# Gated feed-forward kernel on one core: down product with w2 stationary, y turned back by VectorE and transfers

## The chip, the cores and the metric

The kernel runs on one core of one Trainium2 chip. The time is device microseconds of that core, as the median of several executions; the trace comes from one profiled execution. TensorE (PE) multiplies, VectorE (DVE) and ScalarE (ACT) work elementwise, and SyncE (SP) issues nearly all transfers (DMAs).

## The reference

```python
def _attn_ref(x, weight_gen):            # x (4, 4096, 192), weight_gen (4, 4096, 8, 7)
    w = softmax of weight_gen over its last axis (7 taps)
    x_pad = six zero rows ahead of each batch, then x
    out[b, s, h, g] = sum over k of w[b, s, h, k] * x_pad[b, s + k, h, g]    # 8 heads of 24
    return out                           # (4, 4096, 192)

def _moe_ref(x, w_gate, w_val, w_out):   # x (16384, 192), d_ff = 1536
    gate = 1.0 / (1.0 + np.exp(-(x @ w_gate)))
    val = x @ w_val
    return gate * val @ w_out            # (16384, 192), float32
```

The result of the first is the x of the second.

## The kernel before, in words

The 16384 tokens are cut so that partition p holds 128 consecutive ones (SPAN = 128). A tile is TI = 4 of them in each partition, so N = 512 tokens; there are 32 tiles, in 16 pairs. Of a tile, i is its place in the pair (0 or 1), and j or k % 12 the chunk of 128 of the 1536 hidden channels (FC = 12). A tile and a chunk together are a unit: 384 units in all.

For each unit TensorE first makes the up product: gate and value, each as five products of 512 columns (`up_half`, L790 to L807, issue at L805) into one of three PSUM banks `up_ps`. Each operand is split in a rounded part and a rest (hi and lo), which is why there are five. ScalarE applies the sigmoid (L405), VectorE multiplies (`hidden`, L591), ScalarE rounds (`hidden_hi`, L410), VectorE forms the rest (`hidden_lo`, L595). Two units later TensorE makes the down product (`down`, L826 to L845). It takes the 512 tokens in four blocks of 128. For each block, h is the stationary operand and w2 the moving one: h_hi against w2's hi and lo parts side by side (384 columns, L835), then h_lo against the hi part (192 columns, L838). Each block has a PSUM bank of its own, so `y_ps` has the tokens on its partitions and takes four banks. In the program order of TensorE stand up(k + 2) and then down(k).

After the last chunk of a tile ScalarE copies the four banks to SBUF in two halves (`copy_y`, L412 to L421), VectorE adds the two halves of each row (`add_y`, L629, at j = ADD_AT = 3 of the next tile), and SP stores y in one transfer (`store`, L303 to L306, issue at L305). TensorE may not begin the next tile's blocks before `y_copied`.

The other work of VectorE is written out by hand, unit by unit, in the `fill_...` functions: the convolution of the next tile (L221, L237), the softmax, and from tile 5 on the 32x32 block transposes of the result (`flip`, L551, L554, at j = 5). SP turns each of those into 24 transfers (`shuffle`, L308 to L323, issues at L315 and L321), which put the blocks in their places. ScalarE takes them up at j = 9 and 10 (L385, L388), VectorE forms their rest (L561, L565), and TensorE needs both for the next tile's first product. SP works its list in order: in `pair_steps` (L325) each of its waits holds up everything behind it.

The last tile is stored block by block (`copy_last_y` L423, the adds at L769, two transfers at L360).

## Time and profile before

| | us |
|---|---|
| median of 3 runs (1350.54 to 1352.28) | 1351.62 |
| the profiled execution's own time | 1351.07 |
| its span in the trace | 1349.3 |
| TensorE matmul, busy | 1335.5 (99%) |
| TensorE weight loads, busy | 1166.6 (86%) |
| VectorE, busy | 1019.8 (76%) |
| ScalarE, busy | 599.6 (44%) |

The busy time of matmuls overlaps itself: a row of 512 columns is drawn as about 0.39 us long while the next one starts 0.23 us later. The distance between two starts is what a product costs in a row of products. Loads of the stationary operand (PEld) overlap the matmuls ahead of them.

### The profile page before, as it was taken

The numbers are of one execution on the slowest core, as the hardware profiler recorded it, in microseconds if no ns is written. First come the engines' busy times: TensorE is split into PE (matmuls) and PEld (weight loads), VectorE is DVE, ScalarE is ACT, GpSimd is POOL, SyncE is SP. The second block draws the span as 40 slices with busy tenths as digits, with TensorE's granted clock in tenths as the row PEclk, the third lists the DMA queues.
The fourth block names the chain that finished last, engine by engine and source line by source line (L and its number), as shares of the span: only waits on it lengthen the run. The fifth ranks groups of instructions, "written<-read, shape, count | busy, mean of one in ns | idle before, by whom it ended". The sixth has DMA issues, their size and how long they took to land.

```text
span 1349.3 us, 20173 instructions
## 1 busy us (share of the span) xinstructions
PE 1335.5 (99%) x6992; PEld 1166.6 (86%) x6992; DVE 1019.8 (76%) x1472; ACT 599.6 (44%) x959; POOL 0.7 (0%) x6
## 2 busy tenths in 40 slices
PE   7999999999999999999999999999999999999998
PEld 6888888888888888888888888888888888888887
DVE  7878877777777778777787777777777787777843
ACT  4534454353543535444444444444444454344443
POOL 0000000000000000000000000000000000000000
PEclk9999999999999999999999999999999999999999
DMA  6110011201112111121011111111120111111000
GB/s 183 66 42 23 38 45 45 60 22 47 54 41 59 37 35 54 39 59 53 21 54 48 48 53 27 51 47 47 53 59 21 47 56 41 53 23 48 19 12 24
DMA packets 109188, 62.40 MB, mean 46 GB/s; under 512 B 95088, under 2 KB 99952, under 8 KB 109164
## 3 DMA queue, kind: packets, MB, share of 16 engines
q1 hardware_dynamic: 109066, 61.80, 16.1%
q10 hardware_dynamic: 98, 0.30, 0.1%
q8 instruction: 14, 0.23, 0.1%
q14 instruction: 10, 0.08, 0.0%
HBM read 38.84 MB, written 12.58 MB: 38 GB/s over the span
## 4 chain that ended last, share of the span: by engine, by line
PE 98%; DVE 1%; ACT 1%; DMA 0%; issue 0%; DVEq 0%
PE up_ps L805 66%; PE y_ps L835 21%; PE y_ps L838 10%; PE turn_ps L853 0%; PE up_ps L859 0%; DMA gen<-in_weight_gen_dram 0%; DVE hid L591 0%; DVE h_lo L595 0%; ACT h_hi L410 0%; DVE acc L221 0%; ACT sig L405 0%; ACT L405 0%; PE turn_ps L786 0%; DVE a_lo L571 0%; ACT w_parts L438 0%
## 5 line engine op out<-in xcount | busy, mean ns | idle before, releaser
L591 DVE TENSOR_TENSOR hid<-up_ps,sig 128x512 f32<-128x512 f32 x384 | 265.6, 692 | 266.0 <-PE up_ps L805 110.5
L835 PE MATMUL y_ps<-w_parts,h_hi 128*128 128x384 f32 x1536 | 456.4, 353 | 0.0
L410 ACT CAST h_hi<-hid 128x512 fp32r<-128x512 f32 x384 | 238.6, 621 | 446.7 <-DVE hid L591 436.7
L838 PE MATMUL y_ps<-w_parts,h_lo 128*128 128x192 f32 x1536 | 385.1, 251 | 0.0
L405 ACT ACTIVATE sig<-up_ps 128x512 f32<-128x512 f32 x384 | 229.6, 598 | 250.1 <-PE up_ps L805 249.9
L805 PE MATMUL up_ps<-a_hi,w_hi 128*128 128x512 f32 x768 | 310.3, 404 | 0.5 <-ACT a_hi L393 0.3
L838 PEld LDWEIGHTS y_ps<-w_parts,h_lo 128*128 128x128 f32 x1536 | 292.1, 190 | 16.4
L805 PE MATMUL up_ps<-a_rem,w_hi 128*128 128x512 f32 x768 | 304.0, 396 | 0.0
L835 PEld LDWEIGHTS y_ps<-w_parts,h_hi 128*128 128x128 f32 x1536 | 288.4, 188 | 17.0 <-DVE h_lo L595 0.2
L805 PE MATMUL up_ps<-a_hi,w_lo 128*128 128x512 f32 x768 | 302.3, 394 | 0.0
L805 PE MATMUL up_ps<-a_lo,w_hi 128*128 128x512 f32 x768 | 301.6, 393 | 0.0
L595 DVE TENSOR_TENSOR h_lo<-hid,h_hi 128x512 fp32r<-128x512 f32 x384 | 264.5, 689 | 48.8 <-ACT h_hi L410 45.2
L805 PE MATMUL up_ps<-a_rem,w_lo 128*128 128x512 f32 x768 | 299.5, 390 | 0.0
L221 DVE TENSOR_TENSOR tap_x<-x_in,taps 128x768 f32<-128x768 f32 x191 | 181.5, 951 | 0.5 <-PE up_ps L859 0.5
L805 PEld LDWEIGHTS up_ps<-a_rem,w_hi 128*128 128x128 f32 x768 | 143.9, 187 | 34.4 <-DVE a_rem L576 0.2
L805 PEld LDWEIGHTS up_ps<-a_rem,w_lo 128*128 128x128 f32 x768 | 144.3, 188 | 33.6
L805 PEld LDWEIGHTS up_ps<-a_lo,w_hi 128*128 128x128 f32 x768 | 144.3, 188 | 32.2
L805 PEld LDWEIGHTS up_ps<-a_hi,w_hi 128*128 128x128 f32 x768 | 143.9, 187 | 19.5 <-ACT sig L405 1.1
L805 PEld LDWEIGHTS up_ps<-a_hi,w_lo 128*128 128x128 f32 x768 | 145.4, 189 | 14.5
L237 DVE TENSOR_TENSOR acc<-acc,tap_x 128x768 f32<-128x768 f32 x155 | 147.3, 950 | 0.0
L420 ACT COPY y_parts<-y_ps 128x768 f32<-128x768 f32 x62 | 49.9, 805 | 33.4 <-PE y_ps L838 33.4
L221 DVE TENSOR_TENSOR acc<-x_in,taps 128x768 f32<-128x768 f32 x33 | 31.3, 949 | 0.1
(52 smaller groups left out, 328.5 us busy)
## 6 DMA issues: line engine op xcount, KB each, us to landing
x_in<-in_x_dram SPq DMA_DIRECT2D x30, 960.0 KB, 4.7
out_dram<-y SPq DMA_DIRECT2D x31, 384.0 KB, 2.3
turned_main<-flip_main SPq DMA_DIRECT2D x432, 16.0 KB, 1.8
gen<-in_weight_gen_dram SPq DMA_DIRECT2D x16, 224.0 KB, 4.6
turned_rem<-flip_rem SPq DMA_DIRECT2D x216, 16.0 KB, 1.8
w_raw<-in_moe_w_out_dram SPq DMA_DIRECT2D x2, 576.0 KB, 5.6
x_in<-in_x_dram SPq DMA_DIRECT2D x2, 384.0 KB, 3.6
w_raw<-in_moe_w_gate_dram SPq DMA_DIRECT2D x6, 128.0 KB, 5.0
```

The costliest lines, as they stand in the source:

```text
L221: return eng.tensor_tensor(dst[:].rearrange("p i (h g) -> p i h g", h=H), heads, weights.unsqueeze(3).to_broadcast([P, TI, H, G]), ALU.mult)
L237: return eng.tensor_tensor(dst[:], acc[:, :, cols], tap[:, :, cols], ALU.add)
L405: act.activation(sig[k % 2][:], gate_ps(k)[:], ACT.Sigmoid).then_inc(sig_done, 1)
L410: act.copy(h_hi[k % HB][:], hid[k % 2][:]).then_inc(h_hi_done, 1)
L420: act.copy(y_parts[:, 2 * half:2 * half + 2].rearrange("p i a d -> p i (a d)"), y_ps[:, 2 * half:2 * half + 2, 0:2 * D]).then_inc(y_copied, 1)
L591: dve.tensor_tensor(hid[k % 2][:], val_ps(k)[:], sig[k % 2][:], ALU.mult).then_inc(hid_done, 1)
L595: dve.tensor_tensor(h_lo[k % HB][:], hid[k % 2][:], h_hi[k % HB][:].bitcast(F32), ALU.subtract).then_inc(h_lo_done, 1)
L805: mm = pe.matmul(ps[:], w, a[:], start=(n == 0), stop=(n == 4))
L835: pe.matmul(y_ps[:, b, 0:2 * D], h_hi[k % HB][:, cols], w2_parts[:, j].rearrange("p a d -> p (a d)"), start=(j == 0), stop=False, skip_gro ...
L838: mm = pe.matmul(y_ps[:, b, 0:D], h_lo[k % HB][:, cols], w2_parts[:, j, 0], start=False, stop=(j == FC - 1), skip_group_check=True)
```

## The change

The down product swaps its operands: w2 is stationary, h moves. A product then has the 128 output channels on the partitions and all 512 tokens as columns. The 192 output channels are the main 128 and the 64 others (rem). For the main ones there are three products: w2 hi and w2 lo against h_hi, w2 hi against h_lo. For the others one stationary operand holds the hi and the lo part side by side (64 + 64), so two products do, one against h_hi and one against h_lo. That is five products of 512 columns in place of four of 384 and four of 192. A tile takes two PSUM banks (main, rem), and the two tiles of a pair have banks of their own.

y now stands turned, channels on partitions. For each tile VectorE transposes the main bank in 32x32 blocks at j = 3 of the next tile, adds the two halves of the rem bank at j = 6 (ScalarE has copied the lower one, 64 rows, to SBUF) and transposes the sum at j = 7. SP then stores the blocks to their places in 16 + 8 transfers of 16 KB, in runs of 32 numbers. In `pair_steps` a store now stands behind the shuffle and the load of x. The last tile is copied to SBUF by VectorE and ScalarE, turned by TensorE in eight transposes, copied or added again, and stored in one transfer.

```diff
-        w2_parts = sb("w2_parts", [P, FC, 2, D], F32R)
+        w2_parts = sb("w2_parts", [P, FC, 3, P], F32R)
+    Y_AT = (ADD_AT, 6, 7)
+    TILE_STORED = 16 * (MAIN_DMAS + REM_DMAS)
+        def y_bank(i, rem):
+            return y_ps[:, 2 * i + rem]
+        def w2_place(part):
+            return [(slice(0, P), w2_parts[:, :, part]), (slice(P, D), w2_parts[:, :, 2, part * REM:(part + 1) * REM])]
...
-            def store(pair, i):
-                sp.wait_ge(y_done, 2 * pair + i + 1)
-                sp.dma_start(out_rows[:, bass.ds((2 * pair + i) * TI * D, TI * D)],
-                             y[i][:].rearrange("p i d -> p (i d)")).then_inc(stored[i], 16)
+            def store(pair, i, rem):
+
+                back, landed = (back_rem, y_rem_back) if rem else (back_main, y_main_back)
+                sp.wait_ge(landed, 2 * pair + i + 1)
+                rows = out_rows[:, bass.ds((2 * pair + i) * TI * D, TI * D)].rearrange("(c r) (b d) -> r c b d", r=BLK, b=TI)
+                for q in range((REM if rem else P) // BLK):
+                    for c in range(P // BLK):
+                        sp.dma_start(rows[:, c, :, rem * P + q * BLK:rem * P + (q + 1) * BLK],
+                                     back[i][q * BLK:(q + 1) * BLK].rearrange("r (b c d) -> r c b d", b=TI, d=BLK)[:, c])\
+                            .then_inc(stored[i], 16)
...
-                store(pair - 1, 1)
                 shuffle(pair, 1)
                 if there(1):
                     load_x(pair, 1)
-                store(pair, 0)
+                store(pair - 1, 1, 0)
+                store(pair - 1, 1, 1)
...
+                store(pair, 0, 0)
+                store(pair, 0, 1)
...
+            def copy_y(pair, i):
 
                 t = 2 * pair + i
...
+                act.wait_ge(y_part_done, FC * (t + 1))
+                wait(act, y_added, t)
+                act.copy(y_low[:], y_bank(i, 1)[REM:P]).then_inc(y_copied, 1)
...
-                act.copy(w2_parts[:, chunks, 0], w2_raw[:, chunks]).then_inc(w2_hi_done, 1)
+                for cols, place in w2_place(0):
+                    act.copy(place[:, chunks], w2_raw[:, chunks, cols]).then_inc(w2_hi_done, 1)
...
-            def add_y(pair, i):
-
-                dve.wait_ge(y_copied, 4 * pair + 2 * (i + 1))
-                wait(dve, stored[i], 16 * pair)
-                dve.tensor_tensor(y[i][:], y_parts[:, :, 0], y_parts[:, :, 1], ALU.add).then_inc(y_done, 1)
+            def y_back(pair, i, step):
+
+                t = 2 * pair + i
+                if step == 0:
+                    dve.wait_ge(y_part_done, FC * (t + 1))
+                    wait(dve, stored[i], TILE_STORED * pair)
+                    dve.transpose(back_main[i][:], y_bank(i, 0)).then_inc(y_main_back, 1)
+                elif step == 1:
+                    dve.wait_ge(y_copied, t + 1)
+                    dve.tensor_tensor(y_rem[:], y_bank(i, 1)[0:REM], y_low[:], ALU.add).then_inc(y_added, 1)
+                else:
+                    dve.wait_ge(y_added, t + 1)
+                    dve.transpose(back_rem[i][:], y_rem[:]).then_inc(y_rem_back, 1)
...
-                for b in range(TI):
-                    if j == 0 and b % 2 == 0:
-                        wait(pe, y_copied, 2 * (t - 1) + b // 2 + 1)
-                    cols = slice(b * P, (b + 1) * P)
-                    pe.matmul(y_ps[:, b, 0:2 * D], h_hi[k % HB][:, cols],
-                              w2_parts[:, j].rearrange("p a d -> p (a d)"),
-                              start=(j == 0), stop=False, skip_group_check=True)
-                    mm = pe.matmul(y_ps[:, b, 0:D], h_lo[k % HB][:, cols], w2_parts[:, j, 0],
-                                   start=False, stop=(j == FC - 1), skip_group_check=True)
...
+                hi, lo = h_hi[k % HB], h_lo[k % HB]
+                for rem, part, h in ((0, 0, hi), (0, 1, hi), (1, 2, hi), (0, 0, lo), (1, 2, lo)):
+                    mm = pe.matmul(y_bank(i, rem), w2_parts[:, j, part], h[:],
+                                   start=(j == 0 and h is hi and part != 1), stop=(j == FC - 1 and h is lo))
+                mm.then_inc(y_part_done, 1)
...
+            pe.wait_ge(y_last_copied, 2)
+            for rem, bank in ((1, up_ps[0]), (0, turn_ps)):
+                for b in range(TI):
+                    mm = pe.transpose(bank[:, b * P:(b + 1) * P], y_last_t[rem][:, b * P:(b + 1) * P], ident[:])
+                mm.then_inc(y_last_turned, 1)
```

On TensorE, a unit in the middle of a tile, from the last product of up to the next up. Before (up at L805, down at L835 and L838):

```order
L805 MATMUL up_ps<-a_rem,w_lo 128x512
L835 MATMUL y_ps<-w_parts,h_hi 128x384
L838 MATMUL y_ps<-w_parts,h_lo 128x192
L835 MATMUL y_ps<-w_parts,h_hi 128x384
L838 MATMUL y_ps<-w_parts,h_lo 128x192
L835 MATMUL y_ps<-w_parts,h_hi 128x384
L838 MATMUL y_ps<-w_parts,h_lo 128x192
L835 MATMUL y_ps<-w_parts,h_hi 128x384
L838 MATMUL y_ps<-w_parts,h_lo 128x192
L805 MATMUL up_ps<-a_hi,w_hi 128x512
```

The same place now (up stands at L834, down at L865):

```order
L834 MATMUL up_ps<-a_rem,w_hi 128x512
L834 MATMUL up_ps<-a_rem,w_lo 128x512
L865 MATMUL y_ps<-h_hi,w_parts 128x512 x3
L865 MATMUL y_ps<-h_lo,w_parts 128x512 x2
L834 MATMUL up_ps<-a_hi,w_hi 128x512
```

Eight products have become five, all of 512 columns; the order of up and down is the same.

On VectorE, unit j = 3 of an odd tile in the steady loop (hid is the product with the sigmoid, h_lo its rest, attn_main the next tile's convolution). Before:

```order
L595 TENSOR_TENSOR h_lo<-hid,h_hi 128x512
L627 ISA
L174 REGISTER_ALU
L629 TENSOR_TENSOR y<-y_parts 128x768
L588 REGISTER_ALU
L591 TENSOR_TENSOR hid<-up_ps,sig 128x512
```

The same place now:

```order
L614 TENSOR_TENSOR h_lo<-hid,h_hi 128x512
L649 REGISTER_ALU
L183 REGISTER_ALU
L651 STREAM_TRANSPOSE back_main<-y_ps 128x512
L607 REGISTER_ALU
L610 TENSOR_TENSOR hid<-up_ps,sig 128x512
```

The add of y has become a transpose in its place. Units j = 6 and 7 of the same tile, before (top and expo belong to the softmax):

```order
L591 TENSOR_TENSOR hid<-up_ps,sig 128x512
L499 ISA
L501 TENSOR_REDUCE top<-gen 128x64
L595 TENSOR_TENSOR h_lo<-hid,h_hi 128x512
L588 REGISTER_ALU
L591 TENSOR_TENSOR hid<-up_ps,sig 128x512
L507 TENSOR_TENSOR expo<-gen,top 128x448
L595 TENSOR_TENSOR h_lo<-hid,h_hi 128x512
```

The same units now:

```order
L610 TENSOR_TENSOR hid<-up_ps,sig 128x512
L654 TENSOR_TENSOR y_rem<-y_ps,y_low 64x512
L614 TENSOR_TENSOR h_lo<-hid,h_hi 128x512
L518 ISA
L520 TENSOR_REDUCE top<-gen 128x64
L607 REGISTER_ALU
L610 TENSOR_TENSOR hid<-up_ps,sig 128x512
L657 STREAM_TRANSPOSE back_rem<-y_rem 64x512
L614 TENSOR_TENSOR h_lo<-hid,h_hi 128x512
L526 TENSOR_TENSOR expo<-gen,top 128x448
```

An add at j = 6 and a transpose at j = 7 are new; each stands ahead of the unit's h_lo, and the softmax step that stood there has moved behind it.

## Rows read from the trace of the kernel before

**Rows 1.** The page's parts 1 and 2: busy us (share) xinstructions; granted clock in 40 slices.
```profile
PE 1335.5 (99%) x6992; PEld 1166.6 (86%) x6992; DVE 1019.8 (76%) x1472; ACT 599.6 (44%) x959; POOL 0.7 (0%) x6
PEclk9999999999999999999999999999999999999999
```
**Rows 2.** The chain that ended last, shares of the span by engine.
```profile
PE 98%; DVE 1%; ACT 1%; DMA 0%; issue 0%; DVEq 0%
```
**Rows 3.** Waits of TensorE: us in total, times, longest us.
```profile
PE turn_ps L853 <- DVE acc L221: 8.7, 1, 8.7
PE turn_ps L786 <- DVE a_lo L571: 0.4, 2, 0.2
PE up_ps L805 <- ACT sig L405: 0.2, 1, 0.2
```
**Rows 4.** Timeline of TensorE, two far units: start us, us, engine, line, operation.
```profile
187.77 0.41 PE L805 MATMUL up_ps<-a_hi,w_hi 128*128 128x512 f32 x1
188.02 0.39 PE L805 MATMUL up_ps<-a_hi,w_lo 128*128 128x512 f32 x1
...
188.72 0.39 PE L805 MATMUL up_ps<-a_rem,w_lo 128*128 128x512 f32 x1
188.94 0.39 PE L805 MATMUL up_ps<-a_hi,w_hi 128*128 128x512 f32 x1
...
190.10 0.33 PE L835 MATMUL y_ps<-w_parts,h_hi 128*128 128x384 f32 x1
190.27 0.25 PE L838 MATMUL y_ps<-w_parts,h_lo 128*128 128x192 f32 x1
190.36 0.36 PE L835 MATMUL y_ps<-w_parts,h_hi 128*128 128x384 f32 x1
...
191.21 0.41 PE L805 MATMUL up_ps<-a_hi,w_hi 128*128 128x512 f32 x1
...
1270.02 0.41 PE L805 MATMUL up_ps<-a_hi,w_hi 128*128 128x512 f32 x1
```
**Rows 5.** Timeline of the weight loads in a down product.
```profile
603.88 0.19 PEld L835 LDWEIGHTS y_ps<-w_parts,h_hi 128*128 128x128 f32 x1
603.98 0.19 PEld L838 LDWEIGHTS y_ps<-w_parts,h_lo 128*128 128x128 f32 x1
```
**Rows 6.** Groups of instructions with shapes kept apart: busy us, mean ns, idle before.
```profile
L629 DVE TENSOR_TENSOR y<-y_parts 128x768 f32<-128x768 f32 x31 | 29.5, 952 | 0.0
L551 DVE STREAM_TRANSPOSE flip_main<-attn_main 128x512 f32<-128x512 f32 x27 | 18.9, 702 | 0.0
L565 DVE TENSOR_TENSOR a_rem<-turned_rem,a_rem 64x512 fp32r<-64x512 f32 x27 | 18.5, 685 | 1.8 <-ACT a_rem L388 1.0
L393 ACT CAST a_hi<-turn_ps 128x512 fp32r<-128x512 f32 x5 | 2.9, 581 | 3.6 <-PE turn_ps L853 3.6
```
**Rows 7.** Timeline of VectorE, unit j = 7 of a steady tile.
```profile
624.64 0.69 DVE L591 TENSOR_TENSOR hid<-up_ps,sig 128x512 f32<-128x512 f32 x1 [0.91 <-ACT sig L405]
```
**Rows 8.** Timeline of SP's queue (SPq), one steady tile and the next.
```profile
619.08 10.28 SPq L315 DMA_DIRECT2D turned_main<-flip_main  x16
629.49 5.17 SPq L321 DMA_DIRECT2D turned_rem<-flip_rem  x8
634.96 0.34 SPq L300 DMA_DIRECT2D x_in<-in_x_dram  x1
...
660.44 10.28 SPq L315 DMA_DIRECT2D turned_main<-flip_main  x16
```
**Rows 9.** Timeline of ScalarE at the start.
```profile
17.72 1.16 ACT L438 CAST w_parts<-w_raw 128x1152 fp32r<-128x1152 f32 x1
```
**Rows 10.** Timelines: the last products and store, and four transposes of TensorE.
```profile
52.37 0.60 PE L783 MATMUL turn_ps<-ident,attn_main 128*128 128x128 f32 x4
...
1344.80 0.25 PE L838 MATMUL y_ps<-w_parts,h_lo 128*128 128x192 f32 x1
1345.30 0.86 SPq L360 DMA_DIRECT2D out_dram<-y  x2
```

More of the change, by code:

```diff
@@ L345, in _ @@
             load_gen(2)
-            store(0, 0)
+            store(0, 0, 0)
+            store(0, 0, 1)
             load_x(1, 0)
-            store(0, 1)
+            store(0, 1, 0)
+            store(0, 1, 1)
             load_gen(3)
             load_x(1, 1)
-            store(1, 0)
+            store(1, 0, 0)
+            store(1, 0, 1)
             load_x(2, 0)
@@ L357, in _ @@
                 pair_steps(pair)
-            for half in range(2):
-                sp.wait_ge(y_tail_done, 2 * (half + 1))
-                sp.dma_start(out_rows[:, (SPAN - TI + 2 * half) * D:(SPAN - TI + 2 * half + 2) * D],
-                             y[1][:, 2 * half:2 * half + 2].rearrange("p i d -> p (i d)")).then_inc(stored[1], 16)
-            sp.wait_ge(stored[0], 16 * PAIRS)
-            sp.wait_ge(stored[1], 16 * (PAIRS + 1))
+            sp.wait_ge(y_last_done, 2)
+            sp.dma_start(out_rows[:, (SPAN - TI) * D:], y_last[:].rearrange("p i d -> p (i d)")).then_inc(stored[1], 16)
+            sp.wait_ge(stored[0], TILE_STORED * PAIRS)
+            sp.wait_ge(stored[1], TILE_STORED * (PAIRS - 1) + 16)
         @block.gpsimd
@@ L470, in tiles @@
                         exp(pair + 1)
-                    if k % FC == 1 and there:
-                        copy_y(pair, k // FC - 1, 0)
                     if there:
@@ L674, in fill_second @@
                     yield "conv next", n
-                if j == ADD_AT:
-                    yield "add", i
+                if j in Y_AT:
+                    yield "y", Y_AT.index(j)
                 if i == 0:
@@ L736, in tiles @@
                                 w2_parts_lo(step)
-                            elif what == "add":
-                                add_y(pair - 1 + i, 1 - i)
+                            elif what == "y":
+                                y_back(pair - 1 + i, 1 - i, step)
                             elif what == "maximum":
@@ L765, in _ @@
             tiles(PAIRS - 1, True)
-            dve.wait_ge(stored[1], 16 * (PAIRS - 1))
-            for b in range(TI):
-                dve.wait_ge(y_block_copied, b + 1)
-                dve.tensor_tensor(y[1][:, b], y_ps[:, b, 0:D], y_parts[:, b, 1], ALU.add).then_inc(y_tail_done, 1)
+            dve.wait_ge(y_part_done, FC * TILES)
+            dve.tensor_copy(y_last_t[0][:], y_bank(1, 0)).then_inc(y_last_copied, 1)
+            dve.wait_ge(y_last_low, 1)
+            dve.tensor_tensor(y_last[:, :, P:D], up_ps[0][:].rearrange("p (b d) -> p b d", b=TI)[:, :, 0:REM],
+                              y_last_part[:], ALU.add).then_inc(y_last_done, 1)
         @block.tensor
```

69 lines of the change are left out of this document (33 added, 36 removed).

## The prediction

> **What bounds the kernel now.** I read the page first for the engine that is full. Matmuls are busy 99% of the span, VectorE 76%, ScalarE 44%, and the granted clock of TensorE is at its upper level, 2.4 GHz, in all forty slices [rows 1]. The chain of waits says the same from the other side: 98% of what ended last is TensorE [rows 2]. Then I asked for TensorE's own waits: 8.7 us once at the start, and after that the longest is 0.2 us [rows 3]. So TensorE never waits in the body. The time is the number of units times what a unit costs on TensorE, and the whole question is how long eight products of 384 and 192 columns take beside five of 512.
>
> Busy time can't answer it, since rows of matmuls overlap. The timeline does, by the distances between starts [rows 4]. The first gate product of a unit starts at 187.77, that of the next unit at 191.21, and that of a unit 314 units later at 1270.02: (1270.02 - 187.77) / 314 = 3.4467 us a unit. Within the unit, from the second gate product (188.02) to the first down product (190.10) lie nine distances of 512-column products: 2.08 / 9 = 0.2311 us each. What is left, 3.4467 - 2.08 = 1.367 us, are the unit's other nine distances, eight of down and the first of gate. All 371 units that no transpose disturbs show these distances within 0.01, and the mean of the nine is again 0.2311.
>
> How down's 1.11 us (190.10 to 191.21) comes about: 512 columns at 2.4 GHz are 0.2133 us, so a long product pays 0.018 beyond its columns. The down pair of 384 and 192 has 0.240 us of columns; the last three take 190.36 to 191.21, 0.283 each, with a surplus of 0.043, or 0.022 a product. Behind a 192-column product the next start comes late, and the first gate product of the next unit (0.25 instead of 0.231 to its successor) pays that too.
>
> **The change part by part.** *Down, in the body.* A unit loses its eight starts and gets five of 512 columns, which makes it fifteen equal products: 15 x 0.2311 = 3.467 us. That includes the gain of the first gate distance, 0.02. Against 3.4467 this is 0.0205 us more a unit, and x 384 = 7.9 us more. In columns: 2560 in place of 2304, 0.107 us more; against it three products fewer and no short ones, 0.086 less. The bounds of a 512-column distance: 0.224 (mean of 188.72 to 188.94, the one row where the bank changes inside up) and, as no row bounds it from above, as far on the other side, 0.238. For five such, against 5 x 0.2311, that is 0.036 us a unit less or more, 13.6 us either way. I take the mean of nine, as short and long distances alternate in up and cancel.
>
> *Waits of TensorE.* Before, the next tile's first blocks waited for ScalarE's copies; there was no wait to remove [rows 3]. Now the tiles alternate between banks and the wait is for an add a whole tile old. Nothing is gained or lost.
>
> *VectorE.* It loses an add of 0.95 a tile, and gets a transpose of 512 columns, an add and a second transpose over 64 partitions [rows 6]. A 64-partition instruction costs what one of 128 does (0.685), so this is 0.70 + 0.69 + 0.70 = 2.09, less 0.95: 1.14 us a tile of 41.4. The trace shows no transpose out of PSUM; the same columns from SBUF are 0.70, the 768-column add is 0.95, so I take 0.70 and hold 0.6 and 1.0 as ends. At j = 3 the unit becomes shorter. At j = 7 VectorE sat idle 0.91 us ahead of hid alone [rows 7], and h_lo is used by TensorE two units, 6.9 us, after its hid. What hides it is this lead; gone it would be 1.14 a tile, 36 us. In tiles 1 to 3, where two convolution steps stand beside a new instruction, VectorE runs late by some tenths for two units and no turn by TensorE is reached early enough to notice. Cost: 0, at most 1.
>
> *ScalarE.* Two copies of 0.8 a tile become one of about 0.6. It isn't on the path: 0.
>
> *SP and the transfers.* Each tile's store was one issue; now it is 24. The shuffle's 24 took 619.08 to 634.66, 0.64 us each [rows 8]. With the load of x (to 635.3) the stores, issued behind it, take 15.6 us and end at 650.9. The next shuffle began at 660.44, when its flip was done. So SP is 9.5 us early. The back buffers are used again only two tiles later. Behind the waiting stores stand the next shuffle, the load of x and that of gen; only the shuffle is urgent. Cost 0 as long as an issue stays under (660.4 - 635.3) / 24 = 1.05 us. The stored runs shrink from 3 KB to 128 bytes of DRAM.
>
> The Trainium skill (DMA: Bandwidth & Descriptors, Specifications) says that transfers need runs of 512 bytes or more for line rate, and that smaller ones are read, modified and written. No row of this trace shows a 128-byte run into DRAM; the rule speaks for the rival on SP below, and would make it dearer.
>
> *Start.* The w2 rounding on ScalarE, one instruction of 1.16 us [rows 9], becomes two over the same elements. A second instruction of ScalarE costs some 0.15 beyond its elements (1152 in 1.16, 512 in 0.58 [rows 6], which leaves 0.12 fixed). Behind it comes the first sigmoid, on which TensorE waited 0.2 already [rows 3]: +0.15 us.
>
> *End.* Before: the last product started at 1344.80, SP's two issues ran 1345.30 to 1346.16, and the span closed 3.14 later, at 1349.3 [rows 1, 10]: 4.5 us from the last start. Now, one behind the other: the last product 0.39 [rows 4], VectorE's copy 0.69, four transposes 0.60 (the other four lie beside what follows) [rows 10], ScalarE's copy of 256 columns (0.4, between nothing and 0.58) and of 512 (0.58) [rows 6], the issue 0.34 [rows 8], the same 3.14, and about 0.2 for four handovers: 6.3 us. The last down itself starts its last product 4 x 0.231 = 0.92 after its first, not 1.13. Together 6.3 - 4.5 - 0.2 = +1.6 us, with ends 1 and 3.
>
> **The sum.** 7.9 + 0.15 + 1.6 = 9.7 us. On the profiled execution's own 1351.07 (span 1349.3 and 1.8 around it) it gives 1360.8. The median of the runs is 0.55 above that execution, so 1361.3; I say 1361.
>
> **The rivals.**
>
> *Bank changes are cheap (no change).* In up five products in a row go to one bank. In the new down four of the five distances go from one bank to another. If each took the 0.224 seen at the one change inside up, down and what follows it would be 4 x 0.224 + 0.231 = 1.127, the unit 3.438, 0.0085 less than before: -3.3 us, and with the ends +1.75, 1350. For: that row. Against: the change from up to down (the last value product to 190.10) is 0.231, and the short distance stands right behind one of 0.235. Chance 0.12.
>
> *TensorE is held by its weight loads (faster).* Loads are busy 86% [rows 1], 0.19 us each, 18 a unit, 3.4 of the 3.45 us. If they were the limit, a unit of 15 would take 15/18: 2.87 us, and the time would be some 220 us less, 1131. A half-way case, where only the 0.018 surplus of a product goes away behind w2, is 5 x 0.018 x 384 = 35 us less, 1327. Against: in down two loads of 0.19 start 0.10 apart [rows 5], so the drawn length is not what a load occupies, and up's loads leave room each time. Chance of any of it 0.05.
>
> The Trainium skill (Perfetto Trace Analysis, Identifying the Most-Contended Engine) bids one judge TensorE by the busy share of LDWEIGHTS and not by that of matmuls. Taken alone it favours this change, which drops three loads in eighteen; the overlapping loads of this trace show that the share is no measure of room here.
>
> *SP falls behind (slower still).* If a store's issue or landing takes much longer than the shuffle's, each shuffle starts late. The shuffle's last part lands about when ScalarE wants it, and TensorE could do without it for under 2 us more. At 1.3 us an issue SP would be 24 x 1.3 - 25.1 = 6.1 us late each tile, 4 of them seen by TensorE, x 27 tiles: 110 us, about 1470. It decides from 1.05 us an issue. For: a cold issue took 1.8 us once; against: 0.64 in every steady one of the same shape. Chance 0.04.
>
> *The y buffers hold VectorE.* The transpose at j = 3 waits for the stores of two tiles ago. These end 10 us ahead of the next flip, more than 30 ahead of that wait. I give it no chance of its own.
>
> **How the numbers follow.** The forecast has 0.79, bank changes 0.12, loads 0.05, SP 0.04. The likeliest case alone reaches from 1355 (distances of 0.229) to 1367 (0.233 and a longer end). To hold 8 in 10 with a part of the bank case I go down to 1352. About 0.2%, 2.7 us, is what a measurement of this kernel can tell from no change: 1349 to 1354.3. Faster: the loads and a third of the bank case, 0.08. Same: the rest of the bank case and the lowest edge of my own, 0.11. Slower: 0.81.
>
> **What would show it.** In the changed trace: fifteen distances of 0.231 in a unit and a period of 3.467; 3.45 or less refutes the main term. TensorE's waits stay under 1 us in the body. Three new instructions a tile on VectorE of about 0.7 each. SP's stores end 9 us ahead of the next shuffle, 0.64 each. From the last down product to the end some 6.3 us. The prediction is wrong if distances at bank changes differ from those within a bank, if TensorE waits for h_lo or for the turned attention, or if the granted clock leaves its upper level, since the array now streams 3% more columns.

## The result and the profile after

| | before | after |
|---|---|---|
| median of 4 runs, us | 1351.66 | 1336.64 (1336.49 to 1336.98) |
| span in the trace, us | 1349.3 | 1334.7 |
| a unit on TensorE, us | 3.4467 | 3.4000 |
| distance of two up products, us | 0.2311 | 0.2267 |
| distance of two down products, us | 0.09 to 0.20 | 0.2267 |

The ratio of after to before is 0.9891, with an interval of 0.9879 to 0.9904: 1.1% faster. The forecast was 1361, slower, with a range of 1352 to 1367. Sign and range both missed.

The page of after, its parts 1 to 4 (busy us, share, instructions; granted clock; DMA packets; the queue's share of 16 engines; the chain that ended last):

```profile
PE 1320.1 (99%) x5848; PEld 1091.8 (82%) x5848; DVE 1048.1 (79%) x1534; ACT 578.0 (43%) x929; POOL 0.7 (0%) x6
...
PEclk9999999999999999999999999999999999999999
...
DMA packets 211718, 62.45 MB, mean 47 GB/s; under 512 B 201712, under 2 KB 206320, under 8 KB 211692
...
q1 hardware_dynamic: 211594, 61.84, 20.0%
...
PE 96%; SPq 1%; DVE 1%; ACT 1%; issue 1%; DMA 0%; ACTq 0%; DVEq 0%
```

What [rows 1, 2] showed still holds: TensorE is full, it ends the chain, and its clock is at 2.4 GHz in every slice. TensorE's waits in after (us in total, times, longest):

```profile
PE turn_ps L875 <- DVE acc L238: 8.7, 1, 8.7
PE up_ps L925 <- DVE y_last_t L795: 0.8, 1, 0.8
PE up_ps L834 <- DVE a_rem L584: 0.7, 1, 0.7
```

The 8.7 at the start was there before [rows 3], and the second belongs to the new end. The gain is not in waits; it is in the distances. The timeline of TensorE in after, one unit (start us, us drawn, operation, how many in the row):

```profile
601.49 0.39 PE L834 MATMUL up_ps<-a_hi,w_hi 128*128 128x512 f32 x1
601.71 0.39 PE L834 MATMUL up_ps<-a_hi,w_lo 128*128 128x512 f32 x1
...
603.75 0.84 PE L865 MATMUL y_ps<-h_hi,w_parts 128*128 128x512 f32 x3
604.43 0.62 PE L865 MATMUL y_ps<-h_lo,w_parts 128*128 128x512 f32 x2
604.89 0.39 PE L834 MATMUL up_ps<-a_hi,w_hi 128*128 128x512 f32 x1
```

From 601.49 to 604.89 are 3.40 us for fifteen products. Ten of them are the *unchanged* up products: 601.49 to 603.75, 2.26 us. Before, the same ten took 2.33 (187.77 to 190.10 in [rows 4]). As means over the units that nothing disturbs (ns; each number is the distance from one product to the next, the sums are those of the unrounded means):

```
before  up   253.3 229.2 233.3 235.8 224.2 230.8 235.8 228.3 232.5 230.8   sum 2334.2
        down 170.8  88.3 197.5  87.5 195.8  85.8 198.3  88.3               sum 1112.5
after   up   all ten between 226.5 and 226.8                               sum 2266.5
        down all five between 226.5 and 226.8                              sum 1133.5
```

So the edited product itself became 21 ns a unit dearer, x 384 = +8.1 us. The up product, which nobody touched, became 68 ns cheaper, x 384 = -26.0 us. Together -17.9.

The rest of the balance, from the two traces: the first down product starts at 24.82 in place of 24.40, +0.4; the first units and those around transposes, +0.6; a wait behind the steady loop with the unit after it, +1.0 (below); the end +1.3. Sum -14.6, which is the difference of the spans.

### The profile page after: what moved, and what is told of

Its sections match the earlier page's. It is cut to its first block, busy times and chain, and to the rows that moved or that the text cites. A ratio compares the mean times of both kernels' runs of the same rounds, so it can differ in the third digit from the quotient of the medians.

```text
span 1334.7 us, 19596 instructions
## 1 busy us (share of the span) xinstructions
PE 1320.1 (99%) x5848; PEld 1091.8 (82%) x5848; DVE 1048.1 (79%) x1534; ACT 578.0 (43%) x929; POOL 0.7 (0%) x6
## 2 busy tenths in 40 slices
DMA packets 211718, 62.45 MB, mean 47 GB/s; under 512 B 201712, under 2 KB 206320, under 8 KB 211692
## 4 chain that ended last, share of the span: by engine, by line
PE 96%; SPq 1%; DVE 1%; ACT 1%; issue 1%; DMA 0%; ACTq 0%; DVEq 0%
PE up_ps L834 63%; PE y_ps L865 32%; SPq L338 1%; PE turn_ps L875 0%; DMA x_in<-in_x_dram 0%; SPq L344 0%; PE up_ps L881 0%; DVE hid L610 0%; DVE h_lo L614 0%; ACT h_hi L436 0%; DVE acc L238 0%; DMA turned_rem<-flip_rem 0%; ACT sig L431 0%; ACT L431 0%; ACT L458 0%
## 5 line engine op out<-in xcount | busy, mean ns | idle before, releaser
L865 PE MATMUL y_ps<-h_hi,w_parts 128*128 128x512 f32 x1152 | 324.3, 390 | 0.0
L834 PE MATMUL up_ps<-a_hi,w_hi 128*128 128x512 f32 x768 | 299.4, 390 | 1.3 <-DVE a_rem L584 0.7
L834 PE MATMUL up_ps<-a_hi,w_lo 128*128 128x512 f32 x768 | 298.8, 389 | 0.0
L834 PE MATMUL up_ps<-a_rem,w_lo 128*128 128x512 f32 x768 | 298.8, 389 | 0.0
L834 PE MATMUL up_ps<-a_rem,w_hi 128*128 128x512 f32 x768 | 298.8, 389 | 0.0
L834 PE MATMUL up_ps<-a_lo,w_hi 128*128 128x512 f32 x768 | 298.6, 389 | 0.0
L865 PEld LDWEIGHTS y_ps<-h_hi,w_parts 128*128 128x128 f32 x1152 | 215.7, 188 | 44.8 <-DVE h_lo L614 0.4
L865 PE MATMUL y_ps<-h_lo,w_parts 128*128 128x512 f32 x768 | 236.5, 389 | 0.0
L834 PEld LDWEIGHTS up_ps<-a_hi,w_hi 128*128 128x128 f32 x768 | 144.1, 188 | 32.8 <-ACT sig L431 1.3
L834 PEld LDWEIGHTS up_ps<-a_rem,w_hi 128*128 128x128 f32 x768 | 144.1, 188 | 30.1 <-DVE a_rem L595 0.2
L865 PEld LDWEIGHTS y_ps<-h_lo,w_parts 128*128 128x128 f32 x768 | 144.1, 188 | 30.1
L834 PEld LDWEIGHTS up_ps<-a_lo,w_hi 128*128 128x128 f32 x768 | 144.1, 188 | 30.1
L834 PEld LDWEIGHTS up_ps<-a_rem,w_lo 128*128 128x128 f32 x768 | 144.1, 188 | 29.9
L834 PEld LDWEIGHTS up_ps<-a_hi,w_lo 128*128 128x128 f32 x768 | 144.2, 188 | 29.6
L651 DVE STREAM_TRANSPOSE back_main<-y_ps 128x512 f32<-128x512 f32 x31 | 22.0, 708 | 0.0
```

What stands on the lines that cost most here:

```text
L651: dve.transpose(back_main[i][:], y_bank(i, 0)).then_inc(y_main_back, 1)
L834: mm = pe.matmul(ps[:], w, a[:], start=(n == 0), stop=(n == 4))
L865: mm = pe.matmul(y_bank(i, rem), w2_parts[:, j, part], h[:], start=(j == 0 and h is hi and part != 1), stop=(j == FC - 1 and h is lo))
```

## The experiments

The question was why 512-column products cost 0.2267 in after and 0.2311 in before. Theories in the quoted expectations have letters. P: a product shorter than its weight load (192 columns) upsets the stream. It stood against rivals that put it on other differences of the two kernels: Q on the number of products a unit, R on which operand is stationary. After the first four runs a new one was formed, U: the distance is columns / 2.4 GHz + 0.0133 us as long as all products of the stream have one length; *any* change of length makes the next five to nine products dearer. Its rival F: how TensorE's instructions and its loads are fed.

The runs e4, e6, e7, e9, e10 and e11 are one execution each. What is read from them is the distances, which repeat in over 300 units of each trace, and not small differences of the total.

U gives an "even price" for a unit: columns / 2400 + 0.0133 x products, in us. The term 0.0133 is 0.2267 - 512/2400, from after alone. Against it stands what was measured:

| kernel | products, columns of a unit | even price | measured unit | above |
|---|---|---|---|---|
| before | 18, 7424 | 3.333 | 3.447 | 0.113 |
| after | 15, 7680 | 3.400 | 3.400 | 0 |
| 8 x 384 in down (e1) | 18, 8192 | 3.653 | 3.720 | 0.067 |
| one 512 as 256 + 256 (e2) | 16, 7680 | 3.413 | 3.433 | 0.020 |
| one 512 as 384 + 128 (e3) | 16, 7680 | 3.413 | 3.487 | 0.073 |
| no 192 (e4) | 14, 6656 | 2.960 | 3.013 | 0.053 |
| long, then short (e6) | 18, 7424 | 3.333 | 3.460 | 0.127 |
| all 256 (e7) | 30, 7680 | 3.600 | 3.600 | 0 |
| one of 448 (e10) | 15, 7616 | 3.373 | 3.393 | 0.020 |
| roles of before, all 512 (e11) | 18, 9216 | 4.080 | 4.080 | 0 |

Every kernel with one length pays exactly the even price, with 15, 18 or 30 products, and every kernel with more than one length pays more. The runs one by one:

**e1, the short products of before made as long as their neighbours.** It computes h_lo against w2's lo part too.

```diff
-                    mm = pe.matmul(y_ps[:, b, 0:D], h_lo[k % HB][:, cols], w2_parts[:, j, 0],
+                    mm = pe.matmul(y_ps[:, b, 0:2 * D], h_lo[k % HB][:, cols],
+                                   w2_parts[:, j].rearrange("p a d -> p (a d)"),
```

> The kernel before, with the h_lo product of each block widened from 192 to 384 columns (it also takes w2's lo part, so its result is a little closer). Still eight products a unit, still h stationary, but none shorter than the weight load behind it (0.108 us between the closest two loads of before). Theory P (short products): a product shorter than that load breaks the even flow, and each of the ten or so long products behind it pays some 0.0045 us extra. Then up's distances fall from 0.2311 to the 0.2267 of the changed kernel, down's are 384 / 2400 + 0.0133 = 0.1733 each, and the unit is 10 x 0.2267 + 8 x 0.1733 = 3.653 us: against 3.4463, x 384, +79 us, about 1431. Theory Q (count: 18 products a unit are what slows all of them) and theory R (roles: h as the stationary operand does it): up stays at 0.2311, the unit is 3.70 us, +97 us, about 1448.

Measured: 1455.8 us, ratio 1.0774 [1.0752, 1.0795]. The timeline of TensorE in e1, from the last up product on:

```profile
299.81 0.39 PE L805 MATMUL up_ps<-a_rem,w_lo 128*128 128x512 f32 x1
300.04 0.33 PE L835 MATMUL y_ps<-w_parts,h_hi 128*128 128x384 f32 x1
300.21 0.34 PE L838 MATMUL y_ps<-w_parts,h_lo 128*128 128x384 f32 x1
...
301.45 0.39 PE L805 MATMUL up_ps<-a_hi,w_hi 128*128 128x512 f32 x1
301.68 0.40 PE L805 MATMUL up_ps<-a_hi,w_lo 128*128 128x512 f32 x1
```

No product here has 192 columns any more, and still the up products stand 0.2308 apart on average (229.2 233.3 235.8 224.2 230.8 235.8 228.4 232.5 230.8, then 226.7). P's 1431 falls by 25 us. Q and R had up's distances right and a total of 1448; they fall with e7 and e11. The 0.25 at the first gate product is gone; so that one did belong to the short product ahead of it.

**e2, one product of after in two halves.**

```diff
+                        for c in (slice(0, 256), slice(256, N)):
+                            pe.matmul(y_bank(i, 0)[:, c], w2_parts[:, j, 0], lo[:, c],
+                                      start=False, stop=(j == FC - 1), skip_group_check=True)
```

> The changed kernel, with one of the five down products (h_lo against the main hi part) cut in two of 256 columns, the same stationary operand loaded twice. Same columns, one product more a unit, each of 256 still longer (0.107 us of columns and 0.013) than the 0.108 between two loads. Theory P: no break, a unit pays only one fixed part more: 3.400 + 0.0133 = 3.413 us, +5 us, about 1342. Theory Q: one product more of three slows all distances by a third of 0.0044: 3.43 us, +12 us, about 1349. Theory R: as P.

Measured: 1348.55 us, ratio 0.9982 [0.9971, 0.9992]. The timeline of TensorE in e2:

```profile
303.53 0.40 PE L867 MATMUL y_ps<-h_lo,w_parts 128*128 128x256 f32 x2
303.77 0.40 PE L870 MATMUL y_ps<-h_lo,w_parts 128*128 128x512 f32 x1
304.00 0.40 PE L834 MATMUL up_ps<-a_hi,w_hi 128*128 128x512 f32 x1
```

The distances there are 113.3 119.2 | 233.3 235.8 228.3 232.5 230.8, then 226.7 to the end of the unit. One product more, of columns that were there anyway, costs 33 ns a unit and gives back 11.9 of the 15.0 us that the change had brought. Of the 33, 13 are the even price of one more product and 20 are surplus: the five products behind take 27 more than even, the two halves 7 less. P had said 1342: it falls again. Q's 1349 is the measured time, but by chance: it wanted all distances longer, and nine of them are 226.7.

**e3, the same product as 384 + 128.**

```diff
+                        for c in (slice(0, 384), slice(384, N)):
```

> The same cut at 384 + 128 columns. Same count and columns as the cut at 256, but the 128-column product (0.053 us of columns) is far shorter than a load. Theory P: the short one costs 0.108 minus 0.067 = 0.04 itself, and the flow is broken once a unit, so that the next ten or more distances are 0.231 instead of 0.2267: together 3.413 + 0.04 + 10 x 0.0044 = 3.50 us, +38 us, about 1375. Theory Q: as the cut at 256, plus the 0.04: 3.47 us, about 1364. Theory R (roles): no slow distances in up, 3.453 us, about 1357.

Measured: 1368.83 us, ratio 1.013 [1.011, 1.015]. The timeline of TensorE in e3:

```profile
304.75 0.39 PE L867 MATMUL y_ps<-h_lo,w_parts 128*128 128x384 f32 x2
304.98 0.44 PE L870 MATMUL y_ps<-h_lo,w_parts 128*128 128x512 f32 x1
305.26 0.39 PE L834 MATMUL up_ps<-a_hi,w_hi 128*128 128x512 f32 x1
```

The row x2 is the 384 and the 128. The product behind the 128 takes 0.280 (304.98 to 305.26), 0.053 more than even. The 128 itself takes 0.060, 0.007 less than even, so the two together are 0.047 over; P had put this price at 0.04. So a product shorter than its load does have a price of its own, beside the general one: this half of P's idea stands. That only such a product upsets the stream doesn't. None of the three theories had this time (1375, 1364 and 1357).

**e5, the same five products sorted by bank**, one bank change in down in place of three.

```diff
-                for rem, part, h in ((0, 0, hi), (0, 1, hi), (1, 2, hi), (0, 0, lo), (1, 2, lo)):
+                for rem, part, h in ((0, 0, hi), (0, 1, hi), (0, 0, lo), (1, 2, hi), (1, 2, lo)):
```

> The changed kernel, with the five down products ordered by bank (three to the main bank, then two to the rem bank) instead of main, main, rem, main, rem: two bank changes fewer a unit, nothing else. A rival to P says that the changed kernel is fast because its banks change (the shortest distance in up of the kernel before stood at a bank change): then each of the two costs 0.007 us or so, +5 us. By P, Q and R the banks don't matter: 0.2267 everywhere, no difference within 1 us.

Measured: 1336.99 us, ratio 0.9895 [0.9879, 0.9912]; all fifteen distances 226.7 ns. Bank changes cost and give nothing.

**e4, before without its 192-column products**; it leaves out the term h_lo x w2.

```diff
-                    mm = pe.matmul(y_ps[:, b, 0:D], h_lo[k % HB][:, cols], w2_parts[:, j, 0],
-                                   start=False, stop=(j == FC - 1), skip_group_check=True)
```

> The kernel before, without the four products of h_lo against w2 (the down product then has less precision; the time is read for the row of products alone). Fourteen products a unit, ten of 512 columns and four of 384. The run with eight 384s has shown that no product shorter than its load is needed: up's distances stayed slow. Theory U (unevenness): what slows products is that the distance changes from product to product; behind every change from 384 to 512 columns up stays at 0.231 for some nine products. Then the unit is 4 x 0.175 + 9 x 0.231 + 0.229 = 3.01 us. Theory F (feed): the instructions of short products must be fetched faster than TensorE's front end supplies them, a queue runs low, and products are slow while it refills; four 384s run it down half as far as eight did, so up is slow for some four products and then 0.2267: 2.98 us. Theory Q (count): 14 products are fewer than the 15 of the changed kernel, so all are 0.2267: 2.96 us.

Measured: 1225.51 us. The total doesn't judge the theories, since a new wait appeared. From the waits of TensorE in e4:

```profile
PE up_ps L805 <- DVE a_rem L565: 28.8, 27, 1.9
```

With a shorter unit, the turned attention comes too late for all 27 tiles. The 310 units that no wait or transpose disturbs take 3.013 us, as U had it, and their distances are again 233.3 235.8 224.2 230.8 235.8 228.4 232.5 230.8 before two of 226.7.

**e7, everything in halves of 256**: thirty products of one length, twice the loads.

```diff
-                    mm = pe.matmul(ps[:], w, a[:], start=(n == 0), stop=(n == 4))
+                    for c in (slice(0, N // 2), slice(N // 2, N)):
+                        mm = pe.matmul(ps[:, c], w, a[:, c], start=(n == 0 and c.start == 0), stop=(n == 4),
+                                       skip_group_check=True)
```

> The changed kernel, with every product of up and down cut in two of 256 columns: 30 even products a unit. Theory U (unevenness): they are all alike, so each takes 256 / 2400 + 0.0133 = 0.120 us and the unit is 3.600 us: +0.200, +77 us, about 1413. Theory F (feed): thirty products in 3.6 us is more than the front end supplies (18 in 3.45 was near its limit); the distance is then the supply interval itself, the same for all, above 0.120 and up to 0.19: 3.7 to 5.7 us a unit, from 1450 up to 2200. Theory Q (count): as F.

Measured: 1411.7 us. The timeline of TensorE in e7:

```profile
300.30 0.40 PE L835 MATMUL up_ps<-a_hi,w_hi 128*128 128x256 f32 x2
300.54 0.40 PE L835 MATMUL up_ps<-a_hi,w_lo 128*128 128x256 f32 x2
```

Pairs stand 0.24 apart, 120.0 ns a product at all thirty places; 256/2400 + 0.0133 is 0.120. Twice the instructions and loads, loads busy 99% of the span, and no surplus beyond the fixed part: it is neither their number nor the room that a load has. With their number, Q falls too. This is the run that fixes the 0.0133 as a price per product that doesn't depend on length.

**e9, more for TensorE's queue to do**: three more semaphore waits, long met, ahead of each up product but the first of five (3154 semaphore instructions on TensorE in place of 80, eight a unit where the expectation had some sixteen).

```diff
+                    if n:
+                        pe.wait_ge(ident_set, 1)
+                        pe.wait_ge(ident_done, 1)
+                        pe.wait_ge(w1_hi_done, 1)
```

> The changed kernel, with three waits more on TensorE ahead of eight of the ten up products, on semaphores that are long past their value. Nothing waits for anything; TensorE's front end has some sixteen semaphore instructions more a unit to work off. Theory F (feed): they cost supply time, so distances rise above 0.2267, for all if the supply becomes the limit. By the interval that a wait-free instruction can have at most in the kernel before (3.446 us / 36 = 0.096 us) they would bring the unit to at most 3.40 + 16 x 0.096 - slack = 4.2 us, and by F something is seen. Theory U (unevenness): the products stay even, 3.400 us, 1337.

Measured: 1337.58 us, all distances 226.7 ns, the unit 3.400. F falls for instructions of this kind; the loads were e7's question.

**e10, the mildest change of length**: one product of five has 448 columns. It leaves out the term h_lo x w2_hi for 64 tokens of a tile in the main channels.

```diff
+                    c = slice(0, 448 if (rem, h is lo) == (0, True) else N)
+                    mm = pe.matmul(y_bank(i, rem)[:, c], w2_parts[:, j, part], h[:, c],
```

> The changed kernel, with one of the five down products (h_lo against the main hi part) on 448 of the 512 columns; the last 64 tokens of each tile leave that small term out. A slight unevenness, 15 products as before, 64 columns (0.027 us) fewer. Theory U (unevenness): any change of distance makes the next six or more products slow, 6 x 0.0044 = 0.027, which eats the gain: 3.40 us, 1337. Theory F (feed): 0.200 us is still longer than the supply interval, so nothing slows: 3.373 us, 1326. Theory Q: the same as F.

Measured: 1334.34 us, which is 2.3 less than after; 384 times the 6.7 ns below are 2.6. The timeline of TensorE in e10:

```profile
301.66 0.60 PE L866 MATMUL y_ps<-h_lo,w_parts 128*128 128x448 f32 x2
302.10 0.39 PE L834 MATMUL up_ps<-a_hi,w_hi 128*128 128x512 f32 x1
302.33 0.40 PE L834 MATMUL up_ps<-a_hi,w_lo 128*128 128x512 f32 x1
```

The 448 saves 26.7 ns of columns, and the unit is only 6.7 ns shorter: 3.393, where U had 3.400 and F 3.373. The four products behind it take 235.8 228.4 232.5 230.8, as in all uneven kernels. A product far longer than its load does it too; what it has in common with the others is that it is *shorter than its neighbours*.

**e11, the roles of before with one length**: h stationary, w2 moving, eight down products of 512 columns each (the columns beyond those needed are the next chunk's and go to unused places; h_lo takes w2's lo part too, as in e1).

```diff
+                    wide = w2_parts[:].rearrange("p c a d -> p (c a d)")[:, j * 2 * D:j * 2 * D + N]
+                    pe.matmul(y_ps[:, b], h_hi[k % HB][:, cols], wide,
```

> The kernel before, h stationary and w2 moving as there, but each of its eight down products widened to 512 columns (h_hi and h_lo both take w2's hi and lo parts, and 128 columns of other numbers that nobody reads). All 18 products of a unit are alike in length, and the roles and the tokens on the partitions are those of before. Theory U (unevenness): all distances 0.2267, the unit is 18 x 0.2267 = 4.080 us, +0.633, +243 us, about 1595. Theory R (roles: h as the stationary operand slows TensorE, w2 does not): up stays at 0.231 or the down products are slow, 4.12 us or more, from 1610.

Measured: 1593.77 us. The timeline of TensorE in e11, from one unit's last up product to the next unit's first:

```profile
300.84 0.39 PE L807 MATMUL up_ps<-a_rem,w_lo 128*128 128x512 f32 x1
301.07 0.39 PE L838 MATMUL y_ps<-w_parts,h_hi 128*128 128x512 f32 x1
301.30 0.39 PE L840 MATMUL y_ps<-w_parts,h_lo 128*128 128x512 f32 x1
...
302.88 0.39 PE L807 MATMUL up_ps<-a_hi,w_hi 128*128 128x512 f32 x1
```

All eighteen distances are 226.7. The choice of what is stationary has no part in the gain; the change gained because it happened to give down the length that up has.

**e6, before with four long and then four short** down products: fewer changes of length, the same products.

```diff
+                for b in range(TI):
+                    mm = pe.matmul(y_ps[:, b, 0:D], h_lo[k % HB][:, b * P:(b + 1) * P], w2_parts[:, j, 0],
```

> The kernel before, with the same eight down products in another order: the four of 384 columns, then the four of 192. Theory U, in the form in which what counts is that the length changes: three changes a unit (512 to 384, 384 to 192, 192 to 512) in place of nine, but each is followed by a settling that lasts longer than the stretch, so nothing settles: up stays at 0.231, the four 384s take 0.171 to 0.185 as in the run without the 192s (0.708), the four 192s 0.108 each, as long as a load, and the first gate distance rises to 0.25: 0.708 + 0.43 + 0.25 + 2.08 = 3.47 us, +9 us, about 1361. A rival that counts changes (each costs the same 0.113 / 9 = 0.0126 us): 3.333 + 4 x 0.015 for loads + 3 x 0.0126 = 3.43 us, 1345.

Measured: 1356.21 us, 4.8 more than before's 1351.42 next to it; the unit, 3.460, is nearer to U's 3.47 than to the 3.43 of a rival that counts changes. The timeline of TensorE in e6:

```profile
301.15 0.87 PE L834 MATMUL y_ps<-w_parts,h_hi 128*128 128x384 f32 x4
301.86 0.58 PE L838 MATMUL y_ps<-w_parts,h_lo 128*128 128x192 f32 x4
```

Four short ones in a row take 88.3 109.1 111.7 113.3, while the even price of one is 93.3. In a row they stand little more apart than the two closest loads of before, 0.108 (0.10 at the resolution of [rows 5]). Alternating with long ones, as before had them, they cost less: from the second on a pair of 384 and 192 is 285, where 266.7 is even. Down as a whole went from 1112 to 1131 ns a unit by the grouping, up from 2334 to 2329. So two things are at work behind short products, and grouping saves little of the one and pays more for the other. The Trainium skill (TensorE: Matmul & The Clock Gate, section "LDWEIGHTS (loading the stationary operand)") gives a load as its columns / 1.2 GHz, 107 ns for 128. The 0.109 to 0.113 between products of 192 columns agree with it within 6%.

**e12, the flip of the main channels one unit earlier**, on after. It is about another question, the one wait that after had gained. First the rows. SP's queue in after, in a steady tile:

```profile
612.15 10.29 SPq L338 DMA_DIRECT2D turned_main<-flip_main  x16
622.56 5.09 SPq L344 DMA_DIRECT2D turned_rem<-flip_rem  x8
627.97 0.38 SPq L317 DMA_DIRECT2D x_in<-in_x_dram  x1
628.65 7.81 SPq L327 DMA_DIRECT2D out_dram<-back_main  x16
636.64 3.96 SPq L327 DMA_DIRECT2D out_dram<-back_rem  x8
652.95 10.29 SPq L338 DMA_DIRECT2D turned_main<-flip_main  x16
...
1101.81 12.78 SPq L338 DMA_DIRECT2D turned_main<-flip_main  x16
```

The last row is the first shuffle behind the steady loop: 12.78 in place of 10.29 us. In before the one at this place, at 1115.45, took 10.27; why it is longer in after was not found. ScalarE then waits for its last part (timeline of ScalarE in after; in brackets the idle time and its releaser):

```profile
1121.06 0.62 ACT L414 CAST a_rem<-turned_rem 64x512 fp32r<-64x512 f32 x1 [2.30 <-DMA turned_rem<-flip_rem]
```

And TensorE waits 0.7 for a_rem, the third row of its waits above; the unit that ends with this wait lasts 4.235 us and the next 3.539. The next one waits for nothing and has one length, and still it is 0.139 over 3.400. The timeline of TensorE in after, from the end of the wait:

```profile
1122.52 0.50 PE L834 MATMUL up_ps<-a_hi,w_hi 128*128 128x512 f32 x1 [0.67 <-DVE a_rem L584]
1122.86 0.39 PE L834 MATMUL up_ps<-a_hi,w_lo 128*128 128x512 f32 x1
...
1124.25 0.39 PE L834 MATMUL up_ps<-a_lo,w_hi 128*128 128x512 f32 x1
```

The first distance is 0.336, and the six from 1122.86 to 1124.25 are 231 231 236 228 233 230 ns, after which it is 227 again. These are the distances seen behind a change of length. So a pause of TensorE in a stream of one length has the same aftermath, here 29 ns, on top of 109 on the first distance. The pause of after at 28 us shows it as well: 339, then 231 235 229 232 231 and 227. U knows changes of length alone, and so it is not the whole of it.

```diff
-                if j == 5 and (i == 0 or there(1)):
-                    yield "flip", 0
-                    yield "flip", 1
+                if j in (4, 5) and (i == 0 or there(1)):
+                    yield "flip", j - 4
```

> The changed kernel, with VectorE's transpose of the main attention part at j = 4 of a steady tile instead of j = 5 (the rem part stays at j = 5). In the changed kernel TensorE has one wait in the body, 0.7 us with 0.1 of slow start, where SP leaves its loop and issues a shuffle in 15.4 + 2.5 us; the shuffle's start is set by the transpose at j = 5. If the shuffle's late end is the cause, starting it some 1.2 us earlier takes the wait away: -0.8 us, about 1335.8, which is at the edge of what can be measured, and TensorE's waits show no a_rem. A rival: the wait comes from elsewhere (VectorE's own load in that stretch); then it stays, or moves to h_lo.

Measured: 1335.64 us (1335.25 to 1336.3), ratio to before 0.9885 [0.9869, 0.9902]. The shuffle starts at 1100.51, 1.3 us sooner than in after though it is as long, and a_rem has left TensorE's waits, of which the longest beside the two at the ends is now 0.3.

That the shuffle's late end caused that wait is shown. The 1.0 us that it gives is what its rows said, but as a difference of two timed kernels it is at the edge of what can be told, as both intervals overlap. It is the lowest time of the kernels that compute everything.

## Why the prediction was wrong, point by point

**The step that failed is the term "Down, in the body".** It took 0.2311, the mean of nine up distances [rows 4], as the price of a 512-column product, and multiplied by fifteen. That number was the price of a 512-column product *in a stream with shorter ones*. In the even stream, the term reads 15 x 0.2267 = 3.400. The prediction had +7.9 us for this term and -17.9 were measured: a miss of 25.8, of which 15 x 0.0044 x 384 = 25.3 are the distances and the rest is rounding. The forecast of 1361 was 24.4 us too high; the transposes, the wait behind the loop, the start and the end make up the difference.

**Where it would have to be looked for.** The term's bounds, 0.224 to 0.238, held the true distance. But they were applied to down's five products alone; up's ten were held fixed at 0.2311, since the diff doesn't touch them. With the measured 0.2267 for five alone the sum is 8.5 us less and still gives no change. The sign hung on whether up's distances would stay, and that was not put to the question.

**There was a hint in the trace of before.** The prediction says that all 371 units that no transpose disturbs show these distances within 0.01. That margin is as wide as the effect, which is 0.009 at most at any one place. Five of the 371 have other distances: three stand right behind a unit with a transpose, two behind a unit in which one distance of up was longer than usual (542 and 257 ns). The timeline of TensorE in before, one of them:

```profile
36.53 0.40 PE L805 MATMUL up_ps<-a_hi,w_lo 128*128 128x512 f32 x1
...
38.58 0.33 PE L835 MATMUL y_ps<-w_parts,h_hi 128*128 128x384 f32 x1
...
39.69 0.41 PE L805 MATMUL up_ps<-a_hi,w_hi 128*128 128x512 f32 x1
```

From 36.53 to 38.58 are nine distances in 2.05 us, 0.2278 each, where [rows 4] have 2.08. In three of the others it is 2.04, 226.7 ns at all nine places. The same products, operands and banks, and another price: that alone said 0.2311 was no constant of the product. The same eight products of down, of 384 and 192 columns, stand ahead of them too. So down's short products don't make up dearer every time.

**Also part of the failed term:** "short and long distances alternate in up and cancel". The pattern 233.3 235.8 224.2 230.8 235.8 was taken as noise around a mean. It is the aftermath of down's shorter products, the same to the nanosecond in e1, e4 and e6, and it stands wholly above 226.7 but for one place.

**The rivals.** *Bank changes are cheap*: its time of 1350 was nearer by luck, its mechanism is refuted by e5; the 0.224 on which it rested is a place in that pattern. *TensorE is held by its weight loads*: the full case, 1131, is refuted. Its half-way case, "the 0.018 surplus of a product goes away", 1327, was the nearest of all and had the right sign, by luck; what happened is that 0.018 fell to 0.0133, for all fifteen products and not five. Its reason, loads behind w2, is not what the runs show: e11 has h stationary and the same 0.0133. The reading that load share is no measure of room held: loads went from 86% to 82% busy, and in e7 twice as many, 99% busy, fitted without a surplus.

**Steps that held.** *Waits of TensorE*: none in the body, but for the one behind the loop, which was not foreseen (+1.0). *VectorE*: predicted 0.70, 0.69 and 0.70. Groups of VectorE in after:

```profile
L651 DVE STREAM_TRANSPOSE back_main<-y_ps 128x512 f32<-128x512 f32 x31 | 22.0, 708 | 0.0
L657 DVE STREAM_TRANSPOSE back_rem<-y_rem 64x512 f32<-64x512 f32 x31 | 21.5, 694 | 0.0
L654 DVE TENSOR_TENSOR y_rem<-y_ps,y_low 64x512 f32<-64x512 f32 x31 | 20.9, 673 | 0.0
```

Out of PSUM a transpose costs 708 ns against 702 from SBUF [rows 6], so the wide bounds of 0.6 and 1.0 were not needed. VectorE's share rose from 76 to 79%. TensorE's one wait for it in the body, the 0.7 for a_rem, came from the late shuffle.

*SP and the transfers*: the cost was nothing, as said; the price of an issue was overestimated. The 24 stores take 7.81 + 3.96 us, 0.49 each and not 0.64 (the shuffle's, 0.65 by [rows 8]), and SP is done at 640.6, 12 us ahead of the next shuffle at 652.95. The issues page of after (KB each, median us to landing):

```profile
out_dram<-back_main SPq DMA_DIRECT2D x496, 16.0 KB, 1.7
turned_main<-flip_main SPq DMA_DIRECT2D x432, 16.0 KB, 1.8
out_dram<-back_rem SPq DMA_DIRECT2D x248, 16.0 KB, 1.4
```

The prediction weighed the rule of the Trainium skill (DMA: Bandwidth & Descriptors, Specifications) on runs under 512 bytes as speaking for a dearer store. Packets under 512 bytes rose from 95088 to 201712, and the stores in runs of 128 bytes land in 1.4 to 1.7 us, no later than the shuffles; at a queue share of 20% it doesn't bear on the time here.

*Start*: predicted +0.15, measured +0.4 (24.40 to 24.82). One of w2's rounding instructions became two of 832 and 509 ns, in place of one of 1160 [rows 9].

*End*: predicted 6.3 us from the last down product to the end, measured 5.8. The timeline of after's last us:

```profile
1328.71 0.62 PE L865 MATMUL y_ps<-h_lo,w_parts 128*128 128x512 f32 x2
1329.37 0.69 DVE L795 COPY y_last_t<-y_ps 128x512 f32<-128x512 f32 x1 [1.52 <-PE y_ps L865]
1330.12 0.66 PE L925 MATMUL up_ps<-ident,y_last_t 128*128 128x128 f32 x4 [0.78 <-DVE y_last_t L795]
1331.85 0.35 SPq L387 DMA_DIRECT2D out_dram<-y_last  x1
```

The last product starts 0.227 behind 1328.71, at 1328.94, and the span closes at 1334.7. From the last product's start to the issue are 2.91 us, where the prediction's items make 2.86. The rest is the close: 2.5 us behind the issue's end (1332.20 to 1334.7), where it reckoned with the 3.14 that two issues had left in before.

## What to carry to other kernels

On a TensorE-bound kernel, price a unit as columns / 2.4 GHz + 0.0133 us a product only if all its products have one length, and look at the distances of the *unchanged* products too: an edit can make them cheaper or dearer. Here one length took away 113 ns of surplus a unit, while 256 more columns in three fewer products cost 67 (the even prices of before and after), 46 ns a unit to the good; shaving columns off one product of fifteen (e10) lost three quarters of its gain. When the trace shows the same product at two prices, find out what stands ahead of each before using either as a constant.

## What the runs showed of the hardware

- The fixed part of a product with a new stationary operand is 13.3 ns at 512, 256 and (settled, in e1) 384 columns: 226.7, 120.0 and 173.3 ns between starts. The Trainium skill (TensorE: Matmul & The Clock Gate, section "Wait — 56ns, not 53.3ns?") gives N / 2.4 GHz + about 2.5 ns for matmuls back to back, which by estimate would be 15 x 215.8 = 3.24 us a unit. The trace doesn't agree: 3.40, in after, e5, e9 and e12, where each product loads a stationary operand of its own.
- In a steady stream a change of length costs time. One product of 448 among 512s costs 20 ns in all, on the four products behind it (e10). One 512 as 256 + 256 costs 20 ns net, 27 more on the five behind and 7 less on the halves (e2). Behind four or eight products of 384, up is 38 and 40 ns dearer, over eight or nine products (e4, e1), and the 384s themselves carry 15 and 26. A product of 128 columns adds 53 ns on the one that follows (e3).
- A pause of TensorE in a stream of one length has the same aftermath: 336 ns for the first distance, then 231 231 236 228 233 230, then 227 (after, 1122.52).
- The aftermath fades by itself: with enough products of one length behind it the distance is 226.7 again. Before's units were too short for that: up's ten products ended just as it faded, and down began it anew.
- What inside TensorE makes a change of length or a pause cost was not found. Excluded are, each by itself, the roles of the operands (e11), the banks (e5), the number of products and loads (e7), and semaphore instructions in the queue (e9). Nor is it known why five units of before have little or none of the surplus though the same short products stand ahead of them.
